# The first transform of the convolution's input: four 64x64 tiles of TensorE in place of one 98x128 product

### Which function is being tuned?

```python
def _attn_ref(x, v, pos_emb, w1, w2):            # x, v: (1, 12480, 128)
    h_mlp = np.maximum(pos_emb @ w1, 0.0) @ w2   # pos_emb: (12480, 64)
    h_filt = h_mlp * np.exp(-0.01 * pos)[:, None]
    u = x * v
    Uf = np.fft.rfft(u, n=2 * S, axis=1)
    Hf = np.fft.rfft(h_filt, n=2 * S, axis=0)
    y = np.fft.irfft(Uf * Hf[None, :, :], n=2 * S, axis=1)[:, :S, :]
    return x * y

def reference(...):
    x = _attn_ref(...)
    x = square(relu(x @ moe_w_in)) @ moe_w_out           # inner size 2048
    h = x @ moe2_w_in
    return (max(h, 0) + alpha * min(h, 0)) @ moe2_w_out  # inner size 2048
```

### What was edited?

An input chunk's 98 rows are put as 49 even rows on partitions 0 to 48 and 49 odd rows on partitions 64 to 112. Each of its four channels and each of the two blocks is a product of 64 data columns; it is made as four products on the four 64x64 quarters of the array (`by_quarters`): even or odd rows, real or imaginary part, each with a moving operand of 49 columns. The sums of even and odd rows land in different banks; the missing half of the bands follows from them by sum and difference, which ScalarE (two copies of the odd half, one negated) and VectorE (`add_odd_rows`) make. Filter chunks are made as before, with the rows spread over 113 partitions. The x and v loads come in pairs of chunks, each in three transfers of 48, 48 and 2 rows. The order of the chunks changes to four of the filter, four of the input, then six times two and four, then four of the input. VectorE clears the partitions 32 to 63 of the slots once.

```diff
+ROWS = 64 + HALF_R
+ROW_AT = np.concatenate([np.arange(HALF_R), 64 + np.arange(HALF_R)])
+LOAD_ORDER = np.concatenate([ROW_ORDER[:HALF_R - 1], ROW_ORDER[HALF_R:-1], ROW_ORDER[HALF_R - 1::HALF_R]])
...
-    pos_sb = a_u[:, :HID * R]
+    pos_sb = a_u[:, :HID * ROWS]
+    FIRST_R = 9
+    odd_sb = h_words.rearrange("p h n -> p (h n)")[:, FIRST_R * CH * P:FIRST_R * CH * P + 4 * 8 * HALF_R].rearrange(
+        "p (s a w) -> p s a w", s=2, a=2)
...
-    order = "u" + "ruuru" * 8 + "u" * 7
-    chunks = [(kind, order[:n].count(kind)) for n, kind in enumerate(order)]
+    order = "rrrruuuu" + "rruuuu" * 6 + "uuuu"
+    chunks = [(kind, (order[:n].count(kind) + (FIRST_R if kind == "r" else 0)) % (R_CHUNKS if kind == "r" else U_CHUNKS))
+              for n, kind in enumerate(order)]
...
     def sync_program(sp):
-        def load_chunk(j):
-            at = slice(CH * j, CH * (j + 1))
-            if j >= X_SLOTS:
-                sp.wait_ge(spec_done, place["u", j - X_SLOTS] + 1)
-            sp.dma_start(x_slots[:, j % X_SLOTS], ap["x_seq"][:, at, :]).then_inc(x_loaded[j % X_SLOTS], 16)
-            wait(sp, u_ready, j - V_SLOTS + 1)
-            sp.dma_start(v_slots[:, j % V_SLOTS], ap["v_seq"][:, at, :]).then_inc(v_loaded[j % V_SLOTS], 16)
+        def load_pair(i):
+            at, x, v = slice(2 * CH * i, 2 * CH * (i + 1)), i % (X_SLOTS // 2), i % (V_SLOTS // 2)
+            if 2 * i >= X_SLOTS:
+                sp.wait_ge(spec_done, place["u", 2 * i - X_SLOTS + 1] + 1)
+            load_rows_of_pair(x_pairs[:, x], ap["x_seq"], at, x_loaded[x])
+            wait(sp, u_ready, 2 * i - V_SLOTS + 2)
+            load_rows_of_pair(v_pairs[:, v], ap["v_seq"], at, v_loaded[v])
+
+        def load_rows_of_pair(dst, src, at, loaded):
+            most = HALF_R - 1
+            for odd in range(2):
+                sp.dma_start(dst[64 * odd:64 * odd + most], src[most * odd:most * (odd + 1), at, :]).then_inc(loaded, 16)
+            sp.dma_start(dst[most:64 + HALF_R:64], src[2 * most:, at, :]).then_inc(loaded, 16)
...
         def stage1_chunk(n):
...
             if kind == "u":
                 pe.wait_ge(u_ready, j + 1)
-            for c in range(CH):
-                data = x_slots[:, j % X_SLOTS, c, :] if kind == "u" else h_sb[:, CH * j + c, :]
-                last = nc.tensor.matmul(two_banks(n % 3)[:, 256 * c:256 * c + 2 * R], data,
-                                        dft98_sb[:], start=True, stop=True)
+                for c in range(CH):
+                    for blk in range(NB):
+                        last = by_quarters(n, x_slots[:, j % X_SLOTS, c], c, blk)
+            else:
+                for c in range(CH):
+                    last = nc.tensor.matmul(two_banks(n % 3)[:, 256 * c:256 * c + 2 * R], h_sb[:, CH * j + c, :],
+                                            dft98_sb[:ROWS], start=True, stop=True)
             last.then_inc(spec_done, 1)
+
+        def by_quarters(n, data, c, blk):
+            first = CH * blk + c
+            for part in range(2):
+                for odd in range(2):
+                    rows = slice(64 * odd, 64 * odd + HALF_R)
+                    last = nc.tensor.matmul(ps[HALF[part], 2 * (n % 3) + odd, first:first + 8 * HALF_R - 7:8],
+                                            data[rows, N1 * blk:N1 * (blk + 1)], dft98_sb[rows, R * part:R * part + HALF_R],
+                                            start=True, stop=True, tile_position=(64 * odd, N1 * part))
+            return last
...
         for n in range(len(chunks)):
+            kind, j = chunks[n]
             act.wait_ge(spec_done, n + 1)
-            for part in range(2):
-                src, dst = stage1_part(n, 0, part)
-                last = nc.scalar.copy(dst, src)
+            if kind == "r":
+                for part in range(2):
+                    src, dst = stage1_part(n, j, 0, part)
+                    last = nc.scalar.copy(dst, src)
+            else:
+                if j >= 2:
+                    act.wait_ge(copied_1, place["u", j - 2] + 1)
+                odd_half = ps[:, 2 * (n % 3) + 1, :8 * HALF_R]
+                nc.scalar.copy(odd_sb[:, j % 2, 0], odd_half)
+                last = nc.scalar.activation(odd_sb[:, j % 2, 1], odd_half, ACT.Copy, scale=-1.0)
             last.then_inc(copied_0, 1)
...
+        def add_odd_rows(n, j):
+            out = a_u_out[:, :, :, CH * j:CH * (j + 1)].rearrange("p (a k) b c -> p a k b c", a=2)
+            even = ps[:, 2 * (n % 3), :8 * HALF_R].rearrange("p (k b c) -> p k b c", c=CH, b=NB)
+            odd = odd_sb[:, j % 2].rearrange("p a (k b c) -> p a k b c", c=CH, b=NB)
+            nc.vector.tensor_tensor(out, even.unsqueeze(1).to_broadcast([P, 2, HALF_R, NB, CH]), odd, ALU.add
+                                    ).then_inc(copied_1, 1)
+
+        nc.vector.memset(x_slots[32:64], 0.0).then_inc(slots_cleared, 1)
+        nc.vector.memset(v_slots[32:64], 0.0).then_inc(slots_cleared, 1)
         for i in range(MLP_FILLS):
             window_fill(i)
         for n, (kind, j) in enumerate(chunks):
-            dve.wait_ge(spec_done, n + 1)
+            dve.wait_ge(copied_0, n + 1)
             if kind == "r":
-                dve.wait_ge(copied_0, n + 1)
                 add_shifted_block(n, j)
             else:
-                for part in range(2):
-                    src, dst = stage1_part(n, 1, part)
-                    last = nc.vector.tensor_copy(dst, src)
-                last.then_inc(copied_1, 1)
+                add_odd_rows(n, j)
```

More of the change, by code:

```diff
@@ L536, in long_convolution @@
     w1_and_window, w2_sb = carve(2 * P), carve(2 * P)
-    w1_sb, window_sb = w1_and_window[:, :P], w1_and_window[:R, P:]
-    dft98_sb = carve(2 * R)[:R]
+    w1_sb, window_sb = w1_and_window[:, :P], w1_and_window[:, P:]
+    dft98_sb = carve(2 * R)
     shared = taken[0]
     CH, X_SLOTS, V_SLOTS = 4, 8, 4
-    h_sb = carve(HID, P)[:R]
+    h_words = carve(HID, P)
+    h_sb = h_words[:ROWS]
     gt_words = gt[:].rearrange("p h b n w -> p (h b n w)")
-    x_slots = gt_words.rearrange("p (b c n) -> p b c n", b=X_SLOTS, c=CH)[:R]
-    v_slots = carve(V_SLOTS, CH, P)[:R]
+    x_slots = gt_words.rearrange("p (b c n) -> p b c n", b=X_SLOTS, c=CH)
+    v_slots = carve(V_SLOTS, CH, P)
+    x_pairs, v_pairs = (m.rearrange("p (a b) c n -> p a (b c) n", b=2) for m in (x_slots, v_slots))
     stage_1_end = taken[0]
-    pos_sb = a_u[:, :HID * R]
+    pos_sb = a_u[:, :HID * ROWS]
+    FIRST_R = 9
+    odd_sb = h_words.rearrange("p h n -> p (h n)")[:, FIRST_R * CH * P:FIRST_R * CH * P + 4 * 8 * HALF_R].rearrange(
+        "p (s a w) -> p s a w", s=2, a=2)
     taken[0] = shared
@@ L553, in long_convolution @@
     filt = carve(2, 2, 4 * P)
-    assert taken[0] <= shared + HID * P
+    assert taken[0] <= shared + FIRST_R * CH * P
     SUMS = 3
@@ L602, in long_convolution @@
     R_CHUNKS, U_CHUNKS = HID // CH, P // CH
-    order = "u" + "ruuru" * 8 + "u" * 7
-    chunks = [(kind, order[:n].count(kind)) for n, kind in enumerate(order)]
+    order = "rrrruuuu" + "rruuuu" * 6 + "uuuu"
+    chunks = [(kind, (order[:n].count(kind) + (FIRST_R if kind == "r" else 0)) % (R_CHUNKS if kind == "r" else U_CHUNKS))
+              for n, kind in enumerate(order)]
     place = {chunk: n for n, chunk in enumerate(chunks)}
-    units_end = place["r", R_CHUNKS - 1] + 1
+    units_end = max(place["r", j] for j in range(R_CHUNKS)) + 1
     EARLY_UNITS, EARLY_FILTER = units_end + 2, units_end + 3
@@ L613, in long_convolution @@
     mlp_done, h_windowed = sem("mlp_done"), sem("h_windowed")
-    x_loaded = [sem(f"x_loaded{b}") for b in range(X_SLOTS)]
-    v_loaded = [sem(f"v_loaded{b}") for b in range(V_SLOTS)]
+    x_loaded = [sem(f"x_loaded{b}") for b in range(X_SLOTS // 2)]
+    v_loaded = [sem(f"v_loaded{b}") for b in range(V_SLOTS // 2)]
+    slots_cleared, odd_copied = sem("slots_cleared"), sem("odd_copied")
     u_ready, spec_done = sem("u_ready"), sem("spec_done")
@@ L718, in gate_free @@
             return -(-(RAWS * 512 + (n + 1) * S // GATES) // 512)
-        step = HID // POS * R
+        step = HID // POS * ROWS
         for i in range(POS):
@@ L723, in sync_program @@
             sp.dma_start(pos_sb[:, at], ap["pos_t"][:, at]).then_inc(pos_loaded[i], 16)
-        for j in range(U_CHUNKS):
-            load_chunk(j)
+        sp.wait_ge(slots_cleared, 2)
+        for i in range(U_CHUNKS // 2):
+            load_pair(i)
         sp.wait_ge(spec_done, units_end)
@@ L772, in gpsimd_program @@
         for j in range(U_CHUNKS):
[L773 to L776, removed]
+            x = x_slots[:ROWS, j % X_SLOTS]
+            if j % 2 == 0:
+                pool.wait_ge(x_loaded[j % X_SLOTS // 2], 48 * (j // X_SLOTS + 1))
+                pool.wait_ge(v_loaded[j % V_SLOTS // 2], 48 * (j // V_SLOTS + 1))
+            nc.gpsimd.tensor_tensor(x, x, v_slots[:ROWS, j % V_SLOTS], ALU.mult).then_inc(u_ready, 1)
         def add_products(k):
@@ L824, in mlp_fill @@
```

(28 more changed lines are left out.)

### What did one profiled run look like?

One profiled execution on the slowest core, in us unless ns is written; L12 is line 12 of the kernel. 1 busy time (PEld: TensorE's weight loads), 2 busy tenths in 40 slices (PEclk: granted clock), 3 DMA queues, 4 the chain that ended last, 5 costly groups with the idle time before them and its releaser, 6 DMA issues.

```text
span 1359.6 us, 20841 instructions
## 1 busy us (share of the span) xinstructions
PE 1351.2 (99%) x7391; PEld 1135.4 (84%) x7391; DVE 1125.2 (83%) x1409; ACT 1128.3 (83%) x1513; POOL 180.1 (13%) x200
## 2 busy tenths in 40 slices
PE   9999999999999999999999999999999999999999
PEld 8988888888888888888888888888888888888887
DVE  6889899568798879888888878887888878887888
ACT  3678888368888888888888888888888888888887
POOL 4547888310000000000000000000000000000000
PEclk9999999999999999999999999999999999999999
DMA  8548996620000000000000000000000000000000
GB/s 270 175 127 255 283 292 219 197 73 29 24 10 31 33 24 9 8 9 1 8 8 9 8 0 8 8 8 1 8 8 8 8 0 9 8 8 0 8 9 15
DMA packets 53551, 75.42 MB, mean 55 GB/s; under 512 B 5317, under 2 KB 37547, under 8 KB 53467
## 3 DMA queue, kind: packets, MB, share of 16 engines
q1 hardware_dynamic: 52299, 73.45, 17.0%
q10 hardware_dynamic: 1104, 0.73, 0.2%
q0 software_dynamic: 64, 0.07, 0.0%
HBM read 54.93 MB, written 19.23 MB: 55 GB/s over the span
## 4 chain that ended last, share of the span: by engine, by line
PE 95%; DVE 2%; ACT 1%; DMA 1%; issue 1%; POOL 0%; SPq 0%; ACTq 0%; DVEq 0%
PE ps L215 13%; PE ps L230 13%; PE ps L216 13%; PE ps L217 13%; PE ps L231 13%; PE ps L232 13%; PE ps L843 5%; PE ps L882 4%; PE ps L858 3%; PE ps L935 3%; PE ps L866 2%; PE ps L851 1%; PE ps L826 1%; DVE stage L431 0%; DVE g_lo L445 0%
## 5 line engine op out<-in xcount | busy, mean ns | idle before, releaser
L445 DVE TENSOR_TENSOR g_lo<-stage,g_hi 128x1024 fp32r<-128x1024 f32 (+2 forms) x196 | 234.8, 1198 | 150.1 <-ACT g_hi L340 149.5
L230 PE MATMUL ps<-g_hi,w_hi 128*128 128x512 f32 (+2 forms) x800 | 308.9, 386 | 1.1 <-DVE x_lo L421 0.7
L215 PE MATMUL ps<-x_hi,w_hi 128*128 128x512 f32 (+2 forms) x800 | 309.9, 387 | 0.0
L216 PE MATMUL ps<-x_hi,w_lo 128*128 128x512 f32 (+2 forms) x800 | 307.3, 384 | 0.0
L217 PE MATMUL ps<-x_lo,w_hi 128*128 128x512 f32 (+2 forms) x800 | 307.2, 384 | 0.0
L231 PE MATMUL ps<-g_hi,w_lo 128*128 128x512 f32 (+2 forms) x800 | 307.1, 384 | 0.0
L232 PE MATMUL ps<-g_lo,w_hi 128*128 128x512 f32 (+2 forms) x800 | 307.1, 384 | 0.0
L350 ACT ACTIVATE relu<-ps 128x1024 f32<-128x1024 f32 (+2 forms) x200 | 201.6, 1008 | 95.4 <-PE ps L217 93.0
L431 DVE SCALAR_TENSOR_TENSOR stage<-stage,alpha_sb 128x512 f32<-128x512 f32 (+2 forms) x400 | 276.5, 733 | 0.3
L383 ACT ACTIVATE stage<-ps,sign_sb 128x512 f32<-128x512 f32 (+2 forms) x400 | 250.8, 673 | 1.3 <-PE ps L217 0.3
L480 DVE TENSOR_TENSOR g_lo<-g,g_hi 128x1024 fp32r<-128x1024 f32 (+2 forms) x200 | 239.3, 1197 | 12.4 <-ACT g_hi L371 12.2
(11 more groups left out here) (71 smaller groups left out, 1277.6 us busy)
## 6 DMA issues: line engine op xcount, KB each, us to landing
g_dram<-work SPq DMA_DIRECT2D x48, 256.0 KB, 3.8
work<-dft_back SPq DMA_DIRECT2D x66, 128.0 KB, 3.8
gt<-g_dram SPq DMA_DIRECT2D x10, 784.0 KB
gt<-x_seq SPq DMA_DIRECT2D x32, 196.0 KB
work<-v_seq SPq DMA_DIRECT2D x32, 196.0 KB
work<-dft_forward SPq DMA_DIRECT2D x49, 128.0 KB, 3.7
x<-x_gate SPq DMA_DIRECT2D x16, 390.0 KB, 4.8
out_t<-x SPq DMA_DIRECT2D x23, 256.0 KB, 2.0
```

Of the source, the lines that this page charges most:

```text
L215: nc.tensor.matmul(into[:, c, :t], w_hi[k][:, at], x_hi[layer][:, :t], start=True, stop=False)
L216: nc.tensor.matmul(into[:, c, :t], w_lo[k][:, at], x_hi[layer][:, :t], start=False, stop=False)
L230: nc.tensor.matmul(acc[layer][:, :t], w_hi[k][:, at], hi[:, c], start=first, stop=False)
L445: nc.vector.tensor_tensor(lo[:, :, :t], g2[at][:, :, :t], hi[:, :, :t].bitcast(FP32), ALU.subtract).then_inc(g2_lo_ready, 1)
```

### What were the times without the change?

| | before |
|---|---|
| time, median of 3 runs | 1361.83 us (1361.26 to 1362.54) |
| the profiled execution's own time | 1361.73 us |
| its span | 1359.6 us |
| TensorE busy (PE) | 1351.2 us, 99% |
| VectorE (DVE) / ScalarE (ACT) busy | 1125.2 / 1128.3 us, 83% each |
| GpSimd (POOL) busy | 180.1 us, 13% |
| granted TensorE clock | 1.00 in every slice |
| HBM read / written | 54.93 / 19.23 MB |

### What was expected?

TensorE was taken to bound the chunk stage: 32 input chunks at 1.87 us against 1.36 add 16 us, the start 1 to 2 us, the rest stays; +17 us gives 1379 us, range 1357 to 1385 us.

### Did it help?

The edit cost 1.8% of the run time.

| | before | after |
|---|---|---|
| time, median of 4 runs each | 1361.63 us | 1385.26 us (1384.09 to 1387.73) |
| ratio | 1 | 1.0175, 95% interval 1.0157 to 1.0193 |
| profiled execution, its own time / span | 1361.73 / 1359.6 us | 1384.21 / 1382.4 us |
| first chunk product starts | 18.90 us | 20.56 us |
| chunk stage, to the first spectra of the input | 68.40 us | 87.80 us |

The kernel became slower by 23.6 us. Windows over the core (start:end, length, busy us and records of each engine, granted clock, DMA share, GB/s) show where. First of the kernel before: start, chunk stage, and the stretch behind it.

What follows compares the result with a forecast made beforehand.

Steps and rivals of the forecast that it cites:

- a loss of 16 us that did not come: Chunk stage: 32 input chunks on TensorE at 1.87 us each against 1.36, +16 us.
- TensorE bounds this stage: Chunk stage: TensorE runs almost unbroken, 1.36 us a chunk, so the stage follows an input chunk's TensorE cost.
- Quarters keep the pace of 29 ns per record: Input chunks: quarters keep the pace of the later two-halves product, 64 x 29 ns = 1.87 us a chunk.
- The lower pace that the forecast allowed for: Input chunks on TensorE: should the pace be 25 ns a record, the sum is about +9 us.
- the count of records in it: Input chunk on TensorE: eight records become 64 pairs of a load and a product; its time counted as 64 x 29 ns.
- The start adds 1 to 2 us: Kernel start: first chunk needs all eight window fills and `pos_emb` loads with more columns, +1 to 2 us.
- The other side: Chunk stage: row-half loads overlap, 15 ns a record, 1.0 us a chunk; VectorE bounds at 55 us; 1358 us; faster 0.22.
- Its 62 us for the stage of today: Chunk stage before the change: some 62 us, set against 55 us if VectorE bounds it.

### Why was the prediction right in its direction and wrong in its reason and size?

Predicted were 1379 us (1357 to 1385); measured were 1385.26 us, just outside the range. The direction, slower, was right. The main cause of it was not the one that was given, so that 1379 lies as near as it does is luck: a loss of 16 us that did not come stood in the place of one that was not in the sum.

**The main cause.** Cutting an input chunk's four products into 32 quarters makes 64 loads and 64 products of them, and TensorE gets through 256 instructions in 2.15 us. They arrive in blocks of 16 KB, and a block takes longer: with only 8 of the 32 input chunks loaded it took 3.99 us in a stretch in which no other DMA packet moved. TensorE stood still for 15.0 us in the chunk stage, waiting for nothing that the profile shows; 13.5 us of it were nine stops that each ended 1.3 to 1.7 us after a 16 KB packet of instructions was through. Behind some of these stops the granted clock fell from 1.00 to 0.50. With the same loads, order and copies, but 8 products per chunk on two row halves in place of 32 on quarters (16 records for 64; their results land in the wrong places of PSUM, so this kernel serves to measure alone) and the same TensorE time per chunk (1.07 against 1.08 us), the stops were gone and the first 43 chunks took 53.9 us in place of 72.1; the kernel took 1367.86 us in place of 1385.26 (1.0034 of before in place of 1.0175).

**"TensorE bounds this stage": right.** Before, it was idle for 0.55 of 68.4 us. VectorE and GpSimd idled more after the change, not less.

**"Quarters keep the pace of 29 ns per record": wrong, and the step that failed.** The 29 ns came from a product on two halves of the array. On quarters a record takes 17 ns (127 in 2.16 us), so a chunk takes 1.08 us, not 1.87. By this term alone the kernel would have gained 32 x 0.28 = 9.0 us where 16 us of loss were forecast. The lower pace that the forecast allowed for, 25 ns and a loss of 9 us in all, was too slow as well. The Trainium skill, "TensorE: Matmul & The Clock Gate", section "Back-to-back issue gap", gives an issue floor of about 25 ns for products of 1 to 64 columns; the trace does not agree for quarters, where a record takes 17 ns and each record is an instruction (1792 more products and as many more loads fill 14 more packets of 256). Its section "The mechanism" says that weight loads overlap products in flight where the row groups differ, and the quicker pace with alternating row halves fits that; no run here tests it alone.

**What the sum left out.** It had no term for the supply of instructions, though the count of records in it was right, and none for the clock. In the stage, to the first spectra of the input, TensorE's idle time rose by 16.51 - 0.55 = 16.0 us and its busy time by 71.29 - 67.85 = 3.4 us, which is the +19.4 us of the stage. The busy time holds two things of opposite sign, and their split is an estimate. The mean granted clock of 0.86 over 87.8 us would be worth 12.3 us if all work took twice as long at half clock, and the other work would then have fallen by 8.9 us. But 256 quarter records took 7.01 us at half clock against 4.4 at 17 ns each; by such rows the clock costs some 10 us, and the work fell by some 7 us. From the chunks alone a fall of 8 us is to be expected: the 9.0 us above, less 1 us, since a filter chunk on spread rows takes 1.42 us (16 records in 2.85 us) against 1.36. The later start adds 1.6 us, and the half clock that lasts until 111.7 us up to 1.7 us more. Together that is 22.7 of the 22.8 us by which the spans differ.

**"The start adds 1 to 2 us": right.** The chunks start 1.66 us later, and with whole products on the new loads and order the kernel took 1365.13 us, 1.0019 of before, which is all of these changes together.

**The other side, "loads proceed together, a record takes some 15 ns, VectorE bounds the stage, 1358 us":** its pace was nearly right (17 ns) and its time wrong, because neither route looked at how 64 records in 1 us are supplied. Its 62 us for the stage of today are too few by its own rows: 48 chunks at 1.36 us are 65 us. Without the stops, with two products per channel on the two row halves of the array, the kernel did the first 43 chunks 5.2 us faster than before (53.9 against 59.1 us), but gained nothing in the end: 1367.86 us, with a wait of 2.65 us for a table and 16.6 us at half clock behind it, and 1363.26 us against 1362.55 with the first filter spectra made four chunks later, which took that wait away but left a wait of 1.05 us with 6.8 us at half clock behind it.

**What stays open.** How the loss divides between the stops and the clock was computed, not isolated: no run had the stops at full clock. The run with 8 products per chunk changed the form of the products together with their number; that it is the number rests on the length of the blocks and on the times of the packets. With one filter chunk after every two input chunks the stops fell to 7.2 us, as slower use of the blocks would have it, but waits for VectorE and a longer half clock came in and the kernel took 1382.06 us. With three quarters of the x and v chunks not loaded the kernel took 1376.53 us, so these transfers lengthen the stops, by how much each was not measured. Nor was it separated whether small products keep a half clock longer once it is there.

### What carries over to other kernels?

Count instructions per microsecond before cutting products into tiles. Here 256 TensorE instructions in 2.15 us outran a supply that took 3.99 us for 256 when DMA was quiet (and kept up where 256 lasted 3.5 us), while as much work in a quarter of the instructions per chunk ran unbroken. If tiles are wanted, take the largest that give the concurrency (8 products on two row halves took 1.07 us per chunk, 32 on quarters 1.08), and then look at what the shorter stage waits for: a wait of 1 to 3 us in front of TensorE can cost more by the clock behind it than by itself (2.65 us of waiting here, some 7 us by the clock, an estimate).

### What did the runs show of the hardware that was not expected?

- Stops that wait for no semaphore and come after 127 or 128 load-and-product pairs were blocks of instructions that had not arrived. The signs of it in the profile are "issue" in the middle of a chunk and one 16 KB packet on q8 per block, which was through 1.3 to 1.7 us before TensorE went on. The packet itself took 0.9 to 1.5 us.
- Products of 49 rows by 64 columns with 49 moving columns, alternating over four quarters, ran at 17 ns per record; those of 98 rows on two column halves at 29 ns.
- The granted clock fell to 0.50 in or right behind a stop of 2.30 us (38.30 to 40.61 us) and two of 1.34 and 1.56 us close together (the second until 63.80 us), but stayed at 1.00 behind single ones of 1.90 us (until 74.74 us) and 1.83 us (until 81.69 us). The length of a stop does not decide it alone: with only 8 of 32 input chunks loaded, a single stop of 1.83 us was followed by 3.4 us at 0.50. In the changed kernel the clock stayed low for 6.8, 3.4 and 17.1 us, in the last with TensorE busy for 16.46 of 17.00 us.
- Small products did not take twice as long at half clock: 27 ns a quarter record against 17, and 109 ns a record of 49 rows by 128 columns with 98 moving columns against 67.
